# Within-chunk products with the values stationary, turned back through TensorE, and a reordered opening

## The chip, the core and the metric

One NeuronCore of a Trainium2 chip runs the whole program. Its engines work side by side, each through its own queue in order, and wait for each other at semaphores: TensorE (PE in the profile, its weight loads PEld), VectorE (DVE), ScalarE (ACT), GpSimd (POOL) and SyncE (SP), which here only issues DMAs. The metric is the device time of one execution in microseconds (us).

## The reference

The program computes a gated linear attention over 768 steps for 4 batches of 8 heads with 40 elements each, and then two mixtures of experts over the 3072 tokens that come out of it. Only the attention is touched:

```python
for t in range(S):
    m_new = np.maximum(f_gate[:, :, t] + m, i_gate[:, :, t])
    f_stab = np.exp(f_gate[:, :, t] + m - m_new)
    i_stab = np.exp(i_gate[:, :, t] - m_new)
    C = f_stab * C + i_stab * (v_t outer k_t)
    n = f_stab * n + i_stab * k_t
    h_tilde, nq = C @ q_t, n . q_t
    y[:, :, t] = sigmoid(o_gate[:, :, t]) * h_tilde / max(abs(nq), 1)
```

Then `_moe_ref` (soft routing to 32 slots) and `_moe2_ref` (weights balanced in 8 rounds, all 8 experts on every token) follow.

## The kernel before

The attention is cut into 24 groups, each one chunk of 128 steps of one batch with its 8 heads; group i is batch i mod 4, chunk i div 4, so groups 0 to 3 are the first chunk. Everything is fp32; a product of fp32 operands shows as two matmul instructions. In the loop of `attention_pe` TensorE issues, in iteration i: `spread(i+2)` (L446, exponents of the decay, 2 x 512 columns into banks 0 and 1), `scores(i+1)` (L459, k against q into banks 2 and 3, the heads of a pair in the two row halves of the array), the logits of finished chunks (L484, L492), `across(i)` (L503, q against the state, from the second chunk on), `within(i)` (L511, the weighted scores as the stationary operand, the values and a column of ones moving, into bank 4), `share(i)` (L524, keys against weighted values for the state) and `turn_x(i-2)` (L474, transposes of the finished rows). In iterations 0 to 3 two filler products (`keep_busy`, L429) run too, and before the first spread six.

VectorE multiplies scores with the decay (`weigh`, L643), scales the product with the state (L663), adds the within-chunk product to it (L665), grows the state (L684) and normalizes (L691 to L699). Before that it works out the gates in three phases of columns: chunk 0, chunks 1 and 2, chunks 3 to 5 (`gates_scan`, L594 to L607, and `gates_split`). Phase 1 stands ahead of the first weighing, phase 2 behind the weighing of group 1. ScalarE takes the exponentials (`exps`, L378), copies the transposed rows (L386) and applies the sigmoid to the output gates, once for each phase of chunks (`open_gates`, L369, in iterations 0, 2 and 9); exponential and sigmoid each need their table loaded. GpSimd masks the decay (`mask`, L303), spreads the rows of a chunk over the heads (`spread_rows`, L344), fades the state (`fade_state`, L328), multiplies the gates in (`open_out`, L337) and weighs the values (`weigh_values`, L317), in its queue's order.

The order on each engine is written out by hand; nothing is planned by a scheduler. SyncE loads the gates' first chunk, group 0, the rest of the forget gate, the output gates of chunk 0, groups 1 to 3, the gate weights and the output gates of chunks 1 and 2, and then, as slots come free, group i+4 behind the products of group i, with one piece of the experts' weights each. What the attention leaves feeds the routing (L939 to L1049) and then the expert loops (L764 to L788, L1316), which the change leaves alone.

## Time and profile before

| | us |
|---|---|
| runs of the kernel before | 997.31, 998.69, 1002.69 (median 998.69) |
| the profiled execution | 998.44 |
| its span, first to last instruction | 996.7 |
| mean granted clock of TensorE | 0.989 of full speed |
| busy: TensorE, VectorE, ScalarE, GpSimd | 978.8, 522.9, 316.0, 173.1 |

Steps are counted against the profiled execution. Its time has 1.74 us outside the span. Matmuls are pipelined and their ends are modelled, so the duration of one matmul is longer than what it adds to a row of them: starts are compared with starts. "idle before" in brackets, and the engine and line behind the arrow, say how long the engine had stood still ahead of an instruction and what released it.

### The profile page before, as it was taken

What the parts mean: (1) busy time and instruction counts of PE and PEld (TensorE: products, weight loads), DVE (VectorE), ACT (ScalarE), POOL (GpSimd) and SP (SyncE); (2) the same over time, 40 slices, a digit from 0 to 9 for tenths busy, and PEclk for the clock granted to TensorE, in tenths of its full rate; (3) what the DMA queues carried; (4) which work ended last, traced back from release to release, by engine and by line L of the source; (5) the groups of instructions that cost most, each with busy time, mean ns of one, the idle gap of its engine ahead of it and who ended that gap; (6) DMA issues with size and microseconds to landing.
All of it is one profiled execution on the core that took longest, in us unless ns stands there. A gap on an engine that the chain in (4) does not pass through costs nothing.

```text
span 996.7 us, 19103 instructions
## 1 busy us (share of the span) xinstructions
PE 978.8 (98%) x7253; PEld 919.3 (92%) x7253; DVE 522.9 (52%) x1085; ACT 316.0 (32%) x645; POOL 173.1 (17%) x162
## 2 busy tenths in 40 slices
PE   5999999999999999999999999999999999999998
PEld 3688887579899999999999999999999999999997
DVE  4777775336564544544444444454444444444454
ACT  2335222023233333333333333333333333333332
POOL 3377752133004300030002002100300030000000
PEclk7999999999999999999999999999999999999999
DMA  6687769892000100100020002000200020000111
GB/s 172 193 254 211 198 214 332 311 315 76 1 1 16 59 0 0 54 22 0 0 74 0 0 0 74 0 0 0 74 0 0 0 74 0 0 1 21 40 39 60
DMA packets 23677, 71.95 MB, mean 72 GB/s; under 512 B 3600, under 2 KB 7440, under 8 KB 21584
## 3 DMA queue, kind: packets, MB, share of 16 engines
q1 hardware_dynamic: 23344, 70.94, 22.7%
q8 instruction: 30, 0.49, 0.2%
q10 hardware_dynamic: 288, 0.39, 0.1%
q14 instruction: 15, 0.12, 0.0%
HBM read 63.72 MB, written 3.93 MB: 68 GB/s over the span
## 4 chain that ended last, share of the span: by engine, by line
PE 96%; DVE 2%; DMA 1%; issue 0%; POOL 0%; SPq 0%; ACT 0%; DVEq 0%; POOLq 0%
PE bank L776 23%; PE bank L774 23%; PE bank L775 23%; PE bank L764 9%; PE bank L511 4%; PE bank L459 2%; PE bank L503 2%; PE bank L429 1%; PE bank L446 1%; DMA gate<-in_gates 1%; PE bank L1027 1%; PE bank L474 1%; PE bank L987 1%; PE bank L1006 1%; PE bank L524 1%; PE bank L484 1%
## 5 line engine op out<-in xcount | busy, mean ns | idle before, releaser
L788 DVE SCALAR_TENSOR_TENSOR h_lo<-bank,h_hi 128x384 fp32r<-128x384 f32 x512 | 285.4, 558 | 365.6 <-ACT h_hi L783 365.1
L775 PE MATMUL bank<-w_lo,h_hi 128*128 128x320 f32 x1536 | 475.1, 309 | 0.0
L776 PE MATMUL bank<-w_hi,h_lo 128*128 128x320 f32 x1536 | 474.7, 309 | 0.0
L774 PE MATMUL bank<-w_hi,h_hi 128*128 128x320 f32 x1536 | 474.7, 309 | 0.0
L783 ACT ACTIVATE h_hi<-bank 128x384 fp32r<-128x384 f32 x512 | 251.3, 491 | 511.1 <-PE bank L764 511.1
L774 PEld LDWEIGHTS bank<-w_hi,h_hi 128*128 128x128 f32 x1536 | 289.3, 188 | 0.0
L776 PEld LDWEIGHTS bank<-w_hi,h_lo 128*128 128x128 f32 x1536 | 289.2, 188 | 0.0
L775 PEld LDWEIGHTS bank<-w_lo,h_hi 128*128 128x128 f32 x1536 | 288.8, 188 | 0.0
L764 PE MATMUL bank<-cT,a_buf 128*128 (+1 forms) x512 | 174.4, 341 | 0.0
L764 PEld LDWEIGHTS bank<-cT,a_buf 128*128 128x128 f32 x512 | 96.0, 187 | 4.0 <-issue 3.8
L1316 DVE SCALAR_TENSOR_TENSOR acc<-bank,prob,acc 128x320 f32 (+1 forms) x171 | 92.5, 542 | 2.9 <-PE bank L776 2.9
L1294 POOL CAST w_hi<-raw 128x2560 fp32r<-128x2560 f32 x6 | 13.9, 2323 | 452.5 <-DMA raw<-in_m_w 452.5
L511 PEld LDWEIGHTS bank<-nat,wts 128*128 128x128 f32 x384 | 45.3, 192 | 2.5 <-issue 2.0
L511 PE MATMUL bank<-nat,wts 128*128 128x123 f32 x384 | 47.5, 277 | 0.0
L303 POOL TENSOR_SCALAR_AFFINE_SELECT decay<-decay 128x512 f32<-128x512 f32 x48 | 32.3, 696 | 57.7 <-ACT decay L378 57.6
L459 PEld LDWEIGHTS bank<-qk 40*128 40x128 f32 x384 | 24.9, 199 | 14.5 <-issue 8.4
L459 PE MATMUL bank<-qk 40*128 40x128 f32 x384 | 29.7, 297 | 5.7 <-DMA qk<-in_qk_t 5.7
L1296 POOL TENSOR_TENSOR w_lo<-raw,w_hi 128x2560 fp32r<-128x2560 f32 x6 | 34.5, 5756 | 0.5
L378 ACT ACTIVATE decay<-bank 128x512 f32<-128x512 f32 x48 | 26.0, 591 | 19.9 <-PE bank L446 9.2
L643 DVE TENSOR_TENSOR wts<-bank,decay 128x512 f32<-128x512 f32 x48 | 30.9, 685 | 1.8 <-PE bank L459 0.7
L386 ACT ACTIVATE xT<-bank 128x256 f32<-128x256 f32 x24 | 9.2, 382 | 69.2 <-PE bank L474 69.2
L429 PE MATMUL bank<-ones 128*128 128x256 f32 (+1 forms) x68 | 27.5, 537 | 2.3 <-DVE numden L667 1.3
(175 smaller groups left out, 481.5 us busy)
## 6 DMA issues: line engine op xcount, KB each, us to landing
s_w<-in_s_w SPq DMA_DIRECT2D x8, 1280.0 KB, 7.9
raw<-in_m_w SPq DMA_DIRECT2D x8, 1280.0 KB, 6.0
nat<-in_nat SPq DMA_DIRECT2D x24, 372.0 KB, 4.7
s_w<-in_s_w SPq DMA_DIRECT2D x16, 512.0 KB, 6.3
m_w<-in_m_w SPq DMA_DIRECT2D x8, 1024.0 KB, 15.2
qk<-in_qk_t SPq DMA_DIRECT2D x48, 160.0 KB
out<-acc SPq DMA_DIRECT2D x8, 480.0 KB, 2.8
s_w<-in_s_w SPq DMA_DIRECT2D x8, 256.0 KB, 6.4
```

What stands on the lines that cost most here:

```text
L303: pool.affine_select(out=decay[i % 2][:, a, :, :], in_=decay[i % 2][:, a, :, :], compare_op=ALU.is_ge, fill=0.0, base=0, pattern=[[0, PAIR ...
L429: pe.matmul(dst[:, 0:blocks * P], ones[:, :], ones[:, :].unsqueeze(1).to_broadcast([P, blocks, P]), start=True, stop=True)
L459: last = pe.matmul(ps_qk[a][:, n, :], now[rows, 1, n, :], now[rows, 0, n, :], start=True, stop=True)
L511: last = pe.matmul(bank[4][:, h * D1:(h + 3) * D1], wts[i % 2][:, h % 2, h // 2, :], nt[i % SLOTS][:, v1 - 3 * D1:v1], start=True, stop=True)
L764: pe.matmul(bank[6 + j % 2][:, 0:TB], a_buf[par][:, j * P:(j + 1) * P], cT[:, bass.ds(tb * TB, TB)], start=True, stop=True).then_inc(sem(" ...
L774: pe.matmul(dst, h_hi[j % HBUF][:, cols], w2_hi[par][:, j, :], start=j == 0, stop=False)
L775: pe.matmul(dst, h_hi[j % HBUF][:, cols], w2_lo[par][:, j, :], start=False, stop=False)
L776: last = pe.matmul(dst, h_lo[j % HBUF][:, cols], w2_hi[par][:, j, :], start=False, stop=j == FJ - 1)
L783: act.activation(h_hi[j % HBUF][:, :], bank[6 + j % 2][:, 0:TB], ACT.Relu).then_inc(sem("hi_done"), 1)
L788: dve.scalar_tensor_tensor(h_lo[j % HBUF][:, :], bank[6 + j % 2][:, 0:TB], 0.0, h_hi[j % HBUF][:, :].bitcast(F32), ALU.max, ALU.subtract). ...
L1296: pool.tensor_tensor(w2_lo[nxt][:, :, :], raw[nxt][:, :, :], w2_hi[nxt][:, :, :].bitcast(F32), ALU.subtract)\
L1316: dve.scalar_tensor_tensor(dst, bank[TPB * bank_par + ti][:, 0:DM], prob_flat[:, bass.ds(g * (NE + 1) + e, 1)], dst, ALU.mult, ALU.add).th ...
```

## The change

The within-chunk product is turned round. The values become the stationary operand, 64 columns for each head, and the weighted scores move through, 128 columns; the heads of a pair write to the lower and the upper 64 partitions of bank 4. The result has its elements on the partitions, so VectorE copies it to SBUF (`copy_turned`) and TensorE transposes it back in four pieces (`turn_back`), into bank 2, which is also the bank of the scores of the even heads. The scores of the next group wait for the sum that reads it. VectorE's work of a group is put in another order: weighing, scaling, copy, growing of the state, sum, normalizing. In the first chunk ScalarE copies sums and state (`copy_first`).

`spread` takes all 128 rows of the exponents with those of the other batches set to zero: ScalarE picks them (`pick_batch`, into one of two buffers) ahead of time. Group 4 is spread behind the shares of group 2.

The gates' phases move into the loop: phase 1 on VectorE behind the copy of group 0, its split on ScalarE (`split_gates`) and its last steps behind the copy of group 1; phase 2 is dealt out over iterations 2 to 6. The columns of the sums are turned in two parts, into bank 5 in iteration 2 and into bank 0 in iteration 6, with an exponential each (`exp_columns`). The sigmoids are in iterations 1, 3 and 9. The masks for pairs and parity are made ahead of the gates. The DMAs are reordered, there are nine fillers at the start for six, and one in iterations 0 to 3 for two. The functions of VectorE's gate work are cut into smaller ones of the same steps and are left out below.

```diff
     ps_qk = [shaped(bank[2 + a], PAIRS * T, "s (n t) -> s n t", t=T) for a in range(2)]
-    ps_intra = bank[4][:, 2 * D1:2 * D1 + H * D1].rearrange("t (h e) -> t h e", e=D1)
+    ps_vT = shaped(bank[4], PAIRS * T, "e (n t) -> e n t", t=T)
+    ps_intra = bank[2][:, :].rearrange("t (h e) -> t h e", e=LOW)[:, :, LOW - D1:LOW]
...
-        sp.wait_ge(sem("pads_zero"), 1)
-        load_group(0)
+        for i in range(2):
+            sp.wait_ge(sem("pads_zero"), i + 1)
+            load_group(i)
         load_gate(sp, 0, T, S)
+        sp.wait_ge(sem("pads_zero"), SLOTS)
+        load_group(2)
         load_o(0)
-        sp.wait_ge(sem("pads_zero"), SLOTS)
-        for i in range(1, SLOTS):
-            load_group(i)
+        load_group(3)
...
         for i in range(NG):
             if i + SLOTS < NG:
-                sp.wait_ge(sem("sums_ready"), i + 1)
+                sp.wait_ge(sem("within_done"), i + 1)
                 if i < NCS:
                     sp.wait_ge(sem("share_ready"), i + 1)
                 load_group(i + SLOTS)
+            if i == 0:
+                load_o(1)
+            if i == 2:
+                load_gate_weights()
             if i == 3:
                 load_o(2)
...
         for i in range(NG):
-            if i == 1:
+            if i == 2:
                 spread_rows(1)
...
+        def copy_first(i):
+
+            act.wait_ge(sem("sums_ready"), i + 1)
+            if i >= 1:
+                act.wait_ge(sem("num_scaled"), i)
+            act.activation(numden[:, :, :], ps_intra, ACT.Copy).then_inc(sem("sums_read"), 1)
+            act.wait_ge(sem("share_ready"), i + 1)
+            if i == 0:
+                act.wait_ge(sem("state_zero"), B)
+            for a in range(2):
+                rows = slice(LOW * a, LOW * a + D)
+                last = act.activation(state[i][rows, :, a, :], ps_state[rows, :, :], ACT.Copy)
+            last.then_inc(sem("state_ready"), 1)
+
+        def split_gates(p):
+
+            lo, hi = (c * T for c in PHASES[p])
+            act.wait_ge(sem("kinds"), 3)
+            act.wait_ge(sem("gate_c"), p + 1)
+            act.activation(cum_hi[:, lo:hi], gcum[:, lo:hi], ACT.Copy).then_inc(sem("cum_parts"), 1)
+            act.activation(cum_rest[:, lo:hi], gcum[:, lo:hi], ACT.Identity, scale=kind[:, 1:2], bias=sign[:, 3:4]).then_inc(sem("cum_parts"), 1)
+            act.wait_ge(sem("bias_parts"), 3 * p + 1)
+            act.activation(bias_hi[:, lo:hi], gi[:, lo:hi], ACT.Copy).then_inc(sem("bias_parts"), 1)
+            act.activation(bias_rest[:, lo:hi], gi[:, lo:hi], ACT.Identity, scale=kind[:, 3:4], bias=sign[:, 2:3]).then_inc(sem("bias_parts"), 1)
+
...
+        def pick_batch(i):
+
+            b, c = place(i)
+            if b == 0:
+                act.wait_ge(sem("rows_split"), 2 * over_phases(c) + 2)
+            if i == 0:
+                act.wait_ge(sem("batch_masked"), 1)
+            if i >= 2:
+                act.wait_ge(sem("cum_spread"), 2 * (i - 1))
+            act.activation(a_one[i % 2][:, :], a_rows[:, c * T:(c + 1) * T].bitcast(F32), ACT.Copy, scale=batch_mask[:, b:b + 1])\
+               .then_inc(sem("batch_picked"), 1)
+
...
+        def exp_columns(phase, src):
...
         load_gate(act, 1, 0, T)
         load_gate(act, 1, T, S)
+        pick_batch(0)
+        pick_batch(1)
         exps(0)
+        pick_batch(2)
         exps(1)
         for i in range(NG):
             if i >= 3:
                 copy_xT(i - 3)
+            if i == 2:
+                copy_first(i)
             if i + 2 < NG:
                 exps(i + 2)
-            if i == 0:
+            if i == 1:
+                split_gates(1)
+            if i + 3 < NG:
+                pick_batch(i + 3)
+            if i < B and i != 2:
+                copy_first(i)
+            if i == 1:
                 open_gates(0)
-            if i == 1:
-                act.wait_ge(sem("cols_turned"), 1)
-                act.activation(ea[:, 1:NC - 1, :].rearrange("p c (b h) -> p c b h", h=H),
-                               bank[5][:, 0:(NC - 2) * P].rearrange("p (c b k h) -> p c b k h", b=B, k=KINDS, h=H)[:, :, :, 0, :], ACT.Exp)\
-                   .then_inc(sem("ea_ready"), 1)
             if i == 2:
-                act.wait_ge(sem("cols_turned"), 2)
-                act.activation(ea[:, NC - 1, :].rearrange("p (b h) -> p b h", h=H),
-                               bank[5][:, 0:P].rearrange("p (b k h) -> p b k h", b=B, k=KINDS, h=H)[:, :, 0, :], ACT.Exp)\
-                   .then_inc(sem("ea_ready"), 1)
-                act.activation(eal[:, :, :], bank[5][:, P:P + (NC - 2) * BH // 2].rearrange("p (c h) -> p c h", h=BH // 2), ACT.Exp)\
-                   .then_inc(sem("eal_ready"), 1)
+                exp_columns(1, bank[5])
+            if i == 3:
                 open_gates(1)
+            if i == 5:
+                split_gates(2)
+            if i == 6:
+                exp_columns(2, bank[0])
...
         def spread(i):
 
-            b, c = place(i)
-            rows = slice(32 * b, 32 * b + 32)
-            if c == 0 and b == 0:
-                pe.wait_ge(sem("rows_split"), 2)
+            c = i // B
+            pe.wait_ge(sem("batch_picked"), i + 1)
+            if i == 0:
                 pe.wait_ge(sem("cum_placed0"), 1)
-            elif b == 0:
-                pe.wait_ge(sem("rows_split"), 2 * over_phases(c) + 2)
+            elif i % B == 0:
                 pe.wait_ge(sem("cum_placed"), c)
             for a in range(2):
                 if i >= 1:
                     pe.wait_ge(sem("exp_ready"), 2 * (i - 1) + a + 1)
-                pe.matmul(ps_cum[a], a_rows[rows, c * T:(c + 1) * T], cum_of[c % 2][rows, a * PAIRS:(a + 1) * PAIRS, :],
+                pe.matmul(ps_cum[a], a_one[i % 2][:, :], cum_of[c % 2][:, a * PAIRS:(a + 1) * PAIRS, :],
                           start=True, stop=True).then_inc(sem("cum_spread"), 1)
 
...
         def scores(i):
...
                     pe.wait_ge(sem("wts_ready"), 2 * (i - 1) + a + 1)
+            if i >= 2:
+                pe.wait_ge(sem("sums_read"), i - 1)
             for n in range(PAIRS):
                 for a in range(2):
...
         def within(i):
 
             pe.wait_ge(sem("wts_ready"), 2 * i + 2)
             pe.wait_ge(sem(f"nat_in{i % SLOTS}"), nat_landed(i))
-            for h in reversed(range(H)):
-                v1 = PAIRS * KW + (h + 1) * D1
-                last = pe.matmul(bank[4][:, h * D1:(h + 3) * D1], wts[i % 2][:, h % 2, h // 2, :],
-                                 nt[i % SLOTS][:, v1 - 3 * D1:v1], start=True, stop=True)
+            for n in range(PAIRS):
+                for a in range(2):
+                    end = PAIRS * KW + (2 * n + a + 1) * D1
+                    last = pe.matmul(ps_vT[LOW * a:LOW * a + LOW, n, :], nt[i % SLOTS][:, end - LOW:end], wts[i % 2][:, a, n, :],
+                                     start=True, stop=True)
+            last.then_inc(sem("within_done"), 1)
+
+        def turn_back(i):
+
+            pe.wait_ge(sem("vT_ready"), i + 1)
+            if i + 1 < NG:
+                pe.wait_ge(sem("wts_ready"), 2 * (i + 1) + 1)
+            for n in range(PAIRS):
+                last = pe.transpose(bank[2][:, n * P:(n + 1) * P], vT[:, n, :], ident[:, :])
             last.then_inc(sem("sums_ready"), 1)
 
         def share(i):
...
+        def turn_columns(phase, dst):
+
+            lo, hi = PHASES[phase]
+            n = hi - lo
+            pe.wait_ge(sem("gate_c"), phase + 1)
+            for c in range(lo, hi):
+                pe.transpose(dst[:, (c - lo) * P:(c - lo + 1) * P], gcum[:, c * T:(c + 1) * T], ident[:, :])
+            pe.wait_ge(sem("parity_ready"), 3)
+            pe.wait_ge(sem("lastcum_ready"), phase)
+            pe.matmul(dst[:, n * P:n * P + BH], par_mask[:, :, :].rearrange("p a d -> p (a d)"),
+                      lastcum[:, lo - 1:lo + 1, :].rearrange("p c j -> p (c j)"), start=True, stop=True).then_inc(sem("cols_turned"), 1)
+
         pe.wait_ge(sem("ones_ready"), 1)
-        keep_busy(pe, 6, bank[7])
+        keep_busy(pe, 9, bank[7])
         pe.wait_ge(sem("ident_ready"), 1)
         spread(0)
         scores(0)
         spread(1)
         for i in range(NG):
-            if i + 2 < NG:
+            if i == 7:
+                pe.wait_ge(sem("ea_ready"), 2)
+                pe.wait_ge(sem("eal_ready"), 2)
+            if i + 2 < NG and i != 2:
                 spread(i + 2)
             if i + 1 < NG:
...
             if i >= 7 and i % B == 3:
                 turn_logits((i - 7) // B)
             if i >= 1:
-                pe.wait_ge(sem("sums_read"), i)
+                pe.wait_ge(sem("vT_ready"), i)
+            if i >= B + 1:
+                pe.wait_ge(sem("inter_scaled"), i - B)
             if i == B:
-                pe.wait_ge(sem("ea_ready"), 2)
+                pe.wait_ge(sem("ea_ready"), 1)
                 pe.wait_ge(sem("eal_ready"), 1)
             if i < B:
-                keep_busy(pe, 2, bank[4])
+                keep_busy(pe, 1, bank[4])
             across(i)
+            if i == 6:
+                pe.wait_ge(sem("exp_ready"), 2 * (i + 3))
+                turn_columns(2, bank[0])
             within(i)
             share(i)
-            if i == 1:
-                pe.wait_ge(sem("gate_c"), 3)
-                for c in range(1, NC - 1):
-                    last = pe.transpose(bank[5][:, (c - 1) * P:c * P], gcum[:, c * T:(c + 1) * T], ident[:, :])
-                last.then_inc(sem("cols_turned"), 1)
             if i == 2:
-                pe.wait_ge(sem("ea_ready"), 1)
-                pe.transpose(bank[5][:, 0:P], gcum[:, (NC - 1) * T:NC * T], ident[:, :])
-                pe.wait_ge(sem("lastcum_ready"), 1)
-                pe.wait_ge(sem("parity_ready"), 3)
-                pe.matmul(bank[5][:, P:P + (NC - 2) * BH // 2], par_mask[:, :, :].rearrange("p a d -> p (a d)"),
-                          lastcum[:, :, :].rearrange("p c j -> p (c j)"), start=True, stop=True).then_inc(sem("cols_turned"), 1)
+                spread(i + 2)
+                turn_columns(1, bank[5])
             if i >= 2:
                 turn_x(i - 2)
+            turn_back(i)
...
+        def scale_across(i):
...
+            grow = ea[:, c, b * H:(b + 1) * H].unsqueeze(2).to_broadcast([P, H, D1])
+            dve.tensor_tensor(scaled[:, :, :], ps_inter, grow, ALU.mult).then_inc(sem("inter_scaled"), 1)
+
+        def copy_turned(i):
+
+            dve.wait_ge(sem("within_done"), i + 1)
+            if i >= 1:
+                dve.wait_ge(sem("sums_ready"), i)
+            dve.tensor_copy(vT[:, :, :], ps_vT).then_inc(sem("vT_ready"), 1)
+
         def sums(i):
 
+            if i < B:
+                return
+            dve.wait_ge(sem("sums_ready"), i + 1)
+            dve.wait_ge(sem("num_scaled"), i)
+            dve.wait_ge(sem("inter_scaled"), i - B + 1)
+            dve.tensor_tensor(numden[:, :, :], ps_intra, scaled[:, :, :], ALU.add).then_inc(sem("sums_read"), 1)
+
...
 
         weigh(0)
-        gates_split(1)
         for i in range(NG):
             if i + 1 < NG:
                 weigh(i + 1)
+            scale_across(i)
+            copy_turned(i)
...
-                   .then_inc(sem("lastcum_ready"), 1)
+                gates_scan(1)
+                shift_bias(1)
+                last_columns(1)
+            if i == 1:
+                rows_of_sums(1)
+                rows_of_biases(1)
+            if i == 2:
+                scan_max(2)
+                add_before(2)
             if i == 3:
-                gates_split(2)
+                shift_input(2)
+                shift_forget(2)
+            if i == 4:
+                scan_sum(2)
+                shift_bias(2)
+                last_columns(2)
+            if i == 6:
+                rows_of_sums(2)
+                rows_of_biases(2)
             if i >= 7 and i % B == 3:
                 keep_logits((i - 7) // B)
+            grow_state(i)
             sums(i)
-            grow_state(i)
```

## Rows read from the trace of the kernel before

**Rows 1.** The page: busy time of TensorE; the chain that ended last, by engine.

```profile
PE 978.8 (98%) x7253; PEld 919.3 (92%) x7253; DVE 522.9 (52%) x1085; ACT 316.0 (32%) x645; POOL 173.1 (17%) x162
...
PE 96%; DVE 2%; DMA 1%; issue 0%; POOL 0%; SPq 0%; ACT 0%; DVEq 0%; POOLq 0%
```

**Rows 2.** Timeline, TensorE (PE, weight loads PEld), one group: start, duration (us).

```profile
103.43 0.73 PE L446 MATMUL bank<-cum_of,a_rows 32*128 32x512 f32 x2
...
104.09 0.97 PEld L459 LDWEIGHTS bank<-qk 40*128 40x128 f32 x16 [0.36 <-issue]
...
104.09 1.16 PE L459 MATMUL bank<-qk 40*128 40x128 f32 x16
...
105.18 1.12 PE L503 MATMUL bank<-state,qk 104*128 104x123 f32 x8
...
106.14 1.98 PE L511 MATMUL bank<-nat,wts 128*128 128x123 f32 x16
...
108.05 0.39 PEld L524 LDWEIGHTS bank<-vw,nat 128*40 128x40 f32 x16
...
108.05 0.51 PE L524 MATMUL bank<-vw,nat 128*40 128x41 f32 x16
...
108.49 0.55 PE L474 MATMUL bank<-ident,x 128*128 128x128 f32 x3
...
108.97 0.29 PEld L446 LDWEIGHTS bank<-cum_of,a_rows 32*128 32x128 f32 x2 [0.20 <-issue]
```

**Rows 3.** The same timeline, VectorE (DVE).

```profile
104.27 0.17 DVE L691 SCALAR_TENSOR_TENSOR absden<-numden 128x8 f32<-128x8 f32 x1
...
105.64 1.29 DVE L643 TENSOR_TENSOR wts<-bank,decay 128x512 f32<-128x512 f32 x2
...
108.16 0.50 DVE L663 TENSOR_TENSOR scaled<-bank,ea 128x328 f32<-128x328 f32 x1 [1.23 <-PE bank L511]
...
109.11 0.66 DVE L684 TENSOR_TENSOR state<-bank,state_dec 40x164 f32<-40x164 f32 x2
```

**Rows 4.** Timeline of the opening, all engines.

```profile
11.41 1.10 PE L446 MATMUL bank<-cum_of,a_rows 32*128 32x512 f32 x2 [3.15 <-DVE cum_of L632]
...
18.92 0.75 DVE L594 TENSOR_TENSOR_SCAN gate<-gate,gate,gate 128x256 f32<-128x256 f32 x1 [7.66 <-DMA gate<-in_gates]
...
21.45 1.26 DVE L643 TENSOR_TENSOR wts<-bank,decay 128x512 f32<-128x512 f32 x2
...
22.86 2.08 PE L459 MATMUL bank<-qk 40*128 40x128 f32 x16 [5.66 <-DMA qk<-in_qk_t]
...
26.43 1.90 POOL L344 TENSOR_TENSOR cum_of<-m_rows,head_mask 128x1024 fp32r<-128x1024 f32 x1 [1.40 <-DVE a_rows L625]
...
45.38 1.28 ACT L369 ACT_TABLE_LOAD   x1
...
46.67 2.34 ACT L369 ACTIVATE x<-x 128x2560 f32<-128x2560 f32 x1
...
50.72 0.51 PE L524 MATMUL bank<-vw,nat 128*40 128x41 f32 x16
...
62.72 0.73 PE L446 MATMUL bank<-cum_of,a_rows 32*128 32x512 f32 x2
```

**Rows 5.** Stretches: busy time per engine, granted clock, DMA share, GB/s.

```profile
8.00:11.00 3.00, 0.26 (x1) 0.00 (x0) 2.90 (x9) 0.08 (x1) 0.00 (x0) 1.00 0.69 190
...
13.00:16.00 3.00, 2.74 (x19) 1.79 (x15) 0.00 (x0) 0.93 (x3) 1.07 (x3) 0.50 0.98 249
...
24.00:28.00 4.00, 4.00 (x14) 2.16 (x12) 3.96 (x8) 2.94 (x3) 2.60 (x3) 0.50 0.97 312
```

**Rows 6.** The longest pieces of the chain in order of time, one of them.

```profile
190.56 8.75 PE bank L1006 x128
```

**Rows 7.** Groups of instructions by line, 0 to 180 us: busy, mean ns.

```profile
L378 ACT ACTIVATE decay<-bank 128x512 f32<-128x512 f32 x48 | 26.0, 591 | 19.9 <-PE bank L446 9.2 <-DVE wts L643 5.8 <-POOL vw L317 4.7
...
L337 POOL TENSOR_TENSOR x<-scaled_num,x 128x320 f32<-128x320 f32 x24 | 20.6, 860 | 13.5 <-DVE scaled_num L699 13.5
```

143 lines of the change are left out of this document (90 added, 53 removed).

## The prediction

> **What bounds the kernel now.** I read the page first [rows 1]: TensorE is busy for 98% of the span, and 96% of the chain that ended last lies on it. That is an average, so the stretches come next. In the groups of the attention (the steady part, about 60 to 160 us) the timeline of one group [rows 2] shows TensorE passing from one step to the next without a gap: spread of the exponents from 103.43 to 104.09, scores to 105.18, products with the state to 106.14, within-chunk products (L511) to 108.05, shares to 108.49, transposes of x to 108.97. That is 5.54 us, of which L511 takes 1.91. VectorE has slack in it: it idles 1.23 us until L511 is done [rows 3]. The opening is bound otherwise. VectorE waits 7.66 us for the rest of the gates, until 18.92, with the first weighing queued behind, and TensorE 5.66 us for the second group's q and k, until 22.86 [rows 4]. Its clock falls meanwhile: granted 1.00 from 8 to 11 us, 0.50 from 13 to 16 and still from 24 to 28 (of the two levels 2.4 and 1.2 GHz the lower) [rows 5]. The middle and the expert loops are untouched and start from where the attention ends; I count their shift as rigid.
>
> **The part per group.** *Within-chunk products.* Before: 16 instructions (8 products, two passes each) fill 1.91 us, 119 ns each for 123 columns [rows 2]. After: 16 instructions of 128 columns, written alternately to the lower and upper 64 partitions. If the halves of the array work at the same time, this costs about half. Rows that bear on it: scores, two row halves, 128 columns, 16 instructions in 1.09 us (68 ns each) [rows 2]; L1006, four quarters of 32 columns side by side, 128 instructions of 320 columns in 8.75 us, 68 ns each [rows 6], where one at a time at L511's rate would cost 4.5 times that. Bounds: 0.87 us (L1006 makes 4 x 68/320 = 0.85 ns a column and instruction; 128 columns, 16 instructions, two at once) and 2.0 us (128/123 of 1.91, nothing in parallel). I take 1.0, between the first and scores, whose form is nearest.
>
> *Turning back.* Four transposes of 128 columns; three cost 0.48 us [rows 2], so four 0.62.
>
> *The copy on VectorE.* 128x512 out of PSUM: a weighing step of that shape takes half of 1.29, 0.65 us [rows 3]. It hides behind shares and transposes of x (0.92 us) if the weighing, 1.29, and the scaling, 0.50, are done before L511's successor is. They begin when normalizing ends, 1.37 us after it began [rows 3].
>
> *The new wait.* The turned result lies in the scores' bank, so scores of the next group wait until VectorE has read it. From the end of the transposes: 0.11 us of latency (L511 ends 108.05, L663 starts 108.16), 0.50 for the sum, some 0.07 back: 0.68 us, during which only spread (0.66 at most) runs. Queued behind that wait are all later steps of TensorE; on VectorE, the growing of the state (0.66) now stands ahead of the sum, and it waits for GpSimd's fading.
>
> The cycle, from scores to scores, is then 1.09 + 0.96 + 1.0 + 0.44 + 0.48 + 0.62 + 0.68 = 5.27 us: 0.27 less than now, though TensorE loses 0.9 us of products. Picking a batch's rows (ScalarE, under the 0.59 of an exponential of four times the columns [rows 7]; I take 0.35) hides in ScalarE's idle time, and if it did not, spread would start that much later; spread gets full rows for 32, which could save up to the 0.20 us that the weight load waits before L446 [rows 2], but the sum hides the saving. In two of four groups I expect less: where the spreading of rows on GpSimd (1.90 us [rows 4]) meets the normalizing, which then starts the weighing late, nothing is gained; where the logits are kept (two VectorE steps between copy and sum), 0.1 is lost. So four groups gain 0.27 + 0.27 + 0 - 0.1 = 0.4, bounds 0 and 1.5. Over the last 12 regular groups (scores 9 to 21) I take 2.0 off (bounds 0 and 4.5).
>
> **The opening, walked through.** I start from the same point, 11.4 us: nine fillers instead of six cover the 3.15 us pause before the first spread [rows 4], so first scores run at full clock, and the first weighing no longer waits for the gates (some 13.5 instead of 21.45). But the gates' second part is now issued behind group 1, 692 KB; at 249 GB/s [rows 5] 2.8 us, so it lands near 21.7 (bounds 18.9, 22.9). From there VectorE and ScalarE set the pace:
> - The scan and its steps (2.5 us, from 18.92 to 21.45 now [rows 4]) and two small ones end at 24.9; normalizing 26.2; weighing of group 2, 27.5; its copy 28.2; rows 29.2.
> - ScalarE waits for those rows to pick batch 4, then copies group 1's sums and state (1.1, estimated from the VectorE copy rows): 30.7. Only then comes the first sigmoid with its table load (1.28 plus 1.2, half of the second sigmoid's 2.34 [rows 4]): 33.2.
> - GpSimd's gating of group 0 waits for it (0.86 [rows 7]) and blocks the weighing of values (about 0.8) and the spreading of rows (1.90): 36.8. TensorE's spread of group 4 waits there; with the column transposes, x and the turn back 2.4 us: 39.2.
> - ScalarE: copies 1.1, table load 1.28, exponentials 2 x 0.55, pick: 43.1. TensorE pauses 3.9 us. Spread, scores, filler, within end at 46.8, where now group 3's products end at 50.72 [rows 4]: a lead of 3.9 us.
> - Group 3 turned back 48.3. ScalarE copies, loads the table, takes the second sigmoid (2.34), copies xT, reloads, exponentials of group 6: 56.0. GpSimd masks and fades: 57.5. VectorE can grow the state only then, and sum: 58.7. Scores of group 6 wait for that sum; another 4.6 us and the iteration ends at 63.3, where now the next spread starts at 62.72 [rows 4]. The lead is gone: +0.6 (the landing of the gates moves it one to one: -2.2 to +1.8).
> - Groups 6 and 7 carry the last rows (two steps, 1.2 us) between copy and sum, the column transposes (0.6) and the logits: +1.6 more.
> - After TensorE's pause of 3.9 us I expect the lower clock, as behind the pause of 3.15. In the kernel before it was still at 0.50 in a stretch in which TensorE was busy for all of 4.00 us [rows 5]; 4 us of work at half speed cost +2.0 (bounds 0, if the clock holds, and 4.0, if it falls twice).
>
> Hidden at no cost: masks made before the gates land (VectorE idle, 4 us; if that cover were gone, about 1 us), and the loads moved on SyncE's queue: o of phase 1 and the gate weights now stand behind the loads of groups 4 and 6, which wait for products and shares as before and are issued four groups ahead; the gate weights are needed in group 6. Without that lead, each load's time to landing would show. The third sigmoid (group 9) delays fading once: +0.3. At the end, groups without shares or spread have nothing to hide copy and sum: +0.5.
>
> **The sum** against the profiled execution (span 996.7, time 998.44; the median of the runs is 998.69, 0.25 more): 0.6 + 1.6 + 2.0 - 2.0 + 0.3 + 0.5 = +3.0, so 1001.5.
>
> **Two rules against the trace.** *Tables:* the reload from sigmoid to exponential shows as 1.28 us, and the sigmoid starts 0.01 us behind it (45.38 + 1.28, 46.67) [rows 4]. The Trainium skill (ScalarE: Activation LUTs, What ACT_TABLE_LOAD costs) adds a drain of 1.38 us to every switch; by that the four switches on the new path would add 5.5 us (an estimate from that page); the trace shows no such gap. *Modes:* weight loads of scores and spread wait 0.36 and 0.20 us where the rows in use change [rows 2]; shares, which change to half the columns, show no wait. The Trainium skill (TensorEngine Tiling (Array Packing), Key Properties) says that a change of tiling mode drains TensorE. By it the products would carry a gap of 0.2 to 0.4, and 1.0 would be 1.3; for shares the trace disagrees.
>
> **Rivals.**
> 1. *The lead is kept.* The second sigmoid does not reach the sums, because masking and fading of group 4 still fit beside TensorE's work, and the clock does not fall: the lead of 3.9 us stays, groups 6 and 7 cost the column transposes alone (0.6), the steady part gives 2.8: 998.44 - 3.9 + 0.6 - 2.8 + 0.8 = 993.1. For it: the first groups' products end some 10 us earlier than now. Against it: every step of the walk is a wait in the program.
> 2. *Slower: the clock falls more than once.* Between 26 and 43 us TensorE works in pieces of under 3.5 us; each further fall costs 2.0, and two more give 1005.5. It decides from the second fall on.
> 3. *Slower: the halves do not overlap.* 2.0 instead of 1.0 us in some 18 groups: 1001.5 + 18 = 1019. Against it: L1006.
> 4. *Slower: VectorE becomes the bound.* Its steps fill 4.8 us of 5.3; if work on GpSimd stretches normalizing from 1.37 to 1.8 in every group, weighing, copy and sum end 0.43 later and a group takes 5.7, 0.16 more than now: +1.9 in place of -2.0, so 1005.4.
> 5. *Slower: table switches take longer than their load row.* If ScalarE lost as much again behind each of the four loads (1.28 [rows 4]), the path would be 5.1 longer: 1006.6. The rule on the drain, above, stands behind this one; no gap shows in the rows.
>
> **How the numbers follow.** Forecast 1001.5 (997 to 1003.7): 0.46. Rival 1: 0.22. Rival 2: 0.17. Rival 3: 0.06. Rival 4: 0.07. Rival 5: 0.02. A measurement of this kernel hardly tells 0.5% (5 us, so 993.7 to 1003.7) from no change. Faster is rival 1, 0.22; slower are rivals 2 to 5, 0.32; the rest, 0.46, is the forecast's own range. The range over all, 991 to 1008, leaves out rival 3 and the ends of rivals 1, 4 and 5.
>
> **What would show it.** The new products' 16 instructions in about 1.0 us; scores to scores near 5.3 us in plain groups, with VectorE's sum ending last ahead of scores; the second scan near 21.7; TensorE idle for about 4 us near 39 to 43 and its clock at 0.50 behind; scores of group 6 near 58.7, waiting for the sum. I am wrong if the sixth scores start before 55 us, if a group takes under 5.1 or over 5.6, or if the clock stays at 1.00.

## The result and the profile after

The changed kernel takes 1009.49 us (median of five, 1008.35 to 1009.56), the kernel before beside it 998.18: 1.0116 times as long, 95% interval 1.0102 to 1.013. The forecast was 1001.5 within 991 to 1008, so the time lies above the range. The profiled execution took 1009.56, with a span of 1007.8, 11.1 us more than before. Of all executions one, of 1987.78 us in the experiment with both sigmoids together, counts as slow and is left out.

The page has the shape of [rows 1]: TensorE is busy for most of the span, but the chain that ended last runs over it for 92% instead of 96%, and VectorE, "issue", ScalarE and GpSimd have come in.

```profile
PE 972.0 (96%) x7349; PEld 910.5 (90%) x7349; DVE 529.0 (52%) x1091; ACT 331.8 (33%) x690; POOL 173.8 (17%) x162
...
PE 92%; DVE 3%; issue 2%; ACT 1%; DMA 1%; POOL 1%; SPq 0%; DVEq 0%; POOLq 0%; ACTq 0%
```

One plain group in TensorE's timeline of the changed kernel, and VectorE's for its middle (start, duration, engine, line, what; in brackets the idle time before and who ended it). L525 are scores, L569 products with the state, L579 within-chunk products, L601 shares, L540 transposes of x, L589 the turn back, L510 spread:

```profile
89.71 1.16 PE L525 MATMUL bank<-qk 40*128 40x128 f32 x16 [0.22 <-DVE numden L840]
90.80 1.12 PE L569 MATMUL bank<-state,qk 104*128 104x123 f32 x8
91.86 1.09 PE L579 MATMUL bank<-wts,nat 128*64 128x128 f32 x16
92.78 0.48 PE L601 MATMUL bank<-vw,nat 128*40 128x41 f32 x16
93.19 0.55 PE L540 MATMUL bank<-ident,x 128*128 128x128 f32 x3
93.74 0.66 PE L589 MATMUL bank<-ident,vT 128*128 128x128 f32 x4
94.16 0.71 PE L510 MATMUL bank<-cum_of,a_one 128*128 128x512 f32 x2
95.08 1.16 PE L525 MATMUL bank<-qk 40*128 40x128 f32 x16 [0.22 <-DVE numden L840]
...
93.00 0.69 DVE L831 COPY vT<-bank 128x512 f32<-128x512 f32 x1 [0.36 <-PE bank L579]
94.44 0.50 DVE L840 TENSOR_TENSOR numden<-bank,scaled 128x328 f32<-128x328 f32 x1 [0.18 <-PE bank L589]
```

Against [rows 2, 3]: the products, 1.91 us before, are over in 0.92 up to the start of the shares (1.09 by their own row); copy and turn back lie where they were expected; scores wait 0.22 us for VectorE's sum. The group takes 5.37 us where it took 5.54. So the part that the change is about works. The time is lost elsewhere, and the starts of the scores tell where (us; after is on the left of each pair):

| stretch | after | before | difference | forecast |
|---|---|---|---|---|
| to group 7's scores | 70.45 | 63.38 | +7.1 | +0.6, +2.0 for the clock |
| from group 7's to group 9's | 13.89 | 12.05 | +1.8 | +1.6 |
| from group 9's to group 21's | 69.77 | 69.37 | +0.4 | -2.0, third sigmoid +0.3 |
| from group 21's to L1120 (L949) | 30.23 | 28.46 | +1.8 | +0.5 |

They add to 11.1, the whole difference of the spans; the middle and the expert loops are moved rigidly. The opening, in TensorE's timeline of the changed kernel:

```profile
33.97 0.51 PE L601 MATMUL bank<-vw,nat 128*40 128x41 f32 x16 [1.47 <-POOL vw L329]
36.52 1.19 PE L510 MATMUL bank<-cum_of,a_one 128*128 128x512 f32 x2 [2.04 <-issue]
...
38.89 1.06 PE L589 MATMUL bank<-ident,vT 128*128 128x128 f32 x4
43.67 1.22 PE L510 MATMUL bank<-cum_of,a_one 128*128 128x512 f32 x2 [3.72 <-ACT a_one L426]
44.82 2.08 PE L525 MATMUL bank<-qk 40*128 40x128 f32 x16
...
52.01 1.16 PE L525 MATMUL bank<-qk 40*128 40x128 f32 x16 [0.16 <-ACT numden L388]
...
56.72 0.52 PE L540 MATMUL bank<-ident,x 128*128 128x128 f32 x3 [1.17 <-ACT xT L436]
...
59.31 1.22 PE L510 MATMUL bank<-cum_of,a_one 128*128 128x512 f32 x2 [1.64 <-ACT a_one L426]
61.92 2.08 PE L525 MATMUL bank<-qk 40*128 40x128 f32 x16 [1.39 <-DVE numden L840]
...
70.45 1.16 PE L525 MATMUL bank<-qk 40*128 40x128 f32 x16 [0.22 <-DVE numden L840]
```

Scores take 1.16 us at 52.01 and 2.08 at 44.82 and at 61.92, with the same form; the turn back takes 1.06 at 38.89 and 0.66 at 93.74. The windows of the changed kernel (stretch and its length; busy time of PE, PEld, DVE, ACT, POOL; granted clock; DMA share; GB/s) have the clock beside it: at its lower level, 1.2 GHz, from 36 to 48 us and again from 60 to 68, where the kernel before had 1.00 throughout.

```profile
34.00:36.00 2.00, 0.47 (x16) 0.35 (x16) 1.97 (x2) 0.00 (x0) 2.00 (x1) 0.79 0.39 138
36.00:48.00 12.00, 7.76 (x33) 5.52 (x33) 2.88 (x7) 5.56 (x14) 4.72 (x8) 0.50 0.42 114
48.00:58.00 10.00, 8.33 (x106) 6.24 (x104) 7.14 (x15) 6.49 (x9) 3.07 (x3) 0.96 0.59 187
58.00:60.00 2.00, 0.69 (x2) 0.50 (x2) 0.00 (x0) 1.67 (x5) 1.45 (x3) 0.77 0.99 402
60.00:68.00 8.00, 6.61 (x54) 5.72 (x54) 4.14 (x11) 3.38 (x7) 5.53 (x8) 0.50 0.65 223
```

A mean of 0.79 from 34 to 36 us and of 0.77 from 58 to 60 says that the clock fell near 35.2 and near 59.1. So it was down before the pause of 3.72 us (group 4's spread takes 1.19 us at 36.52, and 0.71 at full clock, 94.16), and before the pause of 1.39 us (group 7's spread takes 1.22 at 59.31). It fell in the pauses of 2.04 and of 1.64 us, each of them behind a shorter one, of 1.47 and of 1.17.

### The profile page after: what moved, and what is told of

Same layout as the page of the kernel before. It is cut to its first block, busy times and chain, and to the rows that moved or that the text cites. A ratio compares the mean times of both kernels' runs of the same rounds, so it can differ in the third digit from the quotient of the medians.

```text
span 1007.8 us, 19464 instructions
## 1 busy us (share of the span) xinstructions
PE 972.0 (96%) x7349; PEld 910.5 (90%) x7349; DVE 529.0 (52%) x1091; ACT 331.8 (33%) x690; POOL 173.8 (17%) x162
## 4 chain that ended last, share of the span: by engine, by line
PE 92%; DVE 3%; issue 2%; ACT 1%; DMA 1%; POOL 1%; SPq 0%; DVEq 0%; POOLq 0%; ACTq 0%
PE bank L946 22%; PE bank L947 22%; PE bank L945 22%; PE bank L935 9%; PE bank L525 2%; PE bank L579 2%; PE bank L569 2%; PE bank L589 1%; DMA gate<-in_gates 1%; PE bank L1198 1%; DVE numden L840 1%; PE bank L540 1%; PE bank L1158 1%; PE bank L1177 1%; PE bank L495 1%
## 5 line engine op out<-in xcount | busy, mean ns | idle before, releaser
L525 PEld LDWEIGHTS bank<-qk 40*128 40x128 f32 x384 | 25.5, 199 | 20.2 <-issue 16.6
L315 POOL TENSOR_SCALAR_AFFINE_SELECT decay<-decay 128x512 f32<-128x512 f32 x48 | 33.2, 715 | 60.7 <-ACT decay L415 60.7
L525 PE MATMUL bank<-qk 40*128 40x128 f32 x384 | 29.7, 296 | 10.5 <-DVE numden L840 6.4
L579 PE MATMUL bank<-wts,nat 128*64 128x128 f32 x384 | 27.1, 285 | 0.0
L510 PE MATMUL bank<-cum_of,a_one 128*128 128x512 f32 x48 | 18.8, 472 | 7.9 <-ACT a_one L426 5.4
```

Of the source, the lines that this page charges most:

```text
L315: pool.affine_select(out=decay[i % 2][:, a, :, :], in_=decay[i % 2][:, a, :, :], compare_op=ALU.is_ge, fill=0.0, base=0, pattern=[[0, PAIR ...
L525: last = pe.matmul(ps_qk[a][:, n, :], now[rows, 1, n, :], now[rows, 0, n, :], start=True, stop=True)
L579: last = pe.matmul(ps_vT[LOW * a:LOW * a + LOW, n, :], nt[i % SLOTS][:, end - LOW:end], wts[i % 2][:, a, n, :], start=True, stop=True)
```

## The experiments

The theory after this reading: the clock fell twice, and each fall costs some 3 us. The rival: the chain over ScalarE and GpSimd sets the time, and the low clock only stretches what is waited for anyway. What lies behind L1120 takes 823.5 us in some profiles and 822.0 in others; the 1.5 us arise between L1220 and L1198 of the middle, and their cause was not followed. Kernels are therefore compared by the start of one step in their profiles, and by their times.

**All pauses of the opening filled.**

```
+    def hold_clock(pe, n, dst):
+        for _ in range(n):
+            pe.matmul(dst[:, 2 * P:3 * P], ones[:, :], ones[:, :], start=True, stop=True)
...
+            if i == 3:
+                hold_clock(pe, 15, bank[4])
             if i + 2 < NG and i != 2:
                 spread(i + 2)
```

and in the same way 5 and 8 in iteration 2, 4 in iteration 4, 6 and 5 in iteration 5.

> The changed kernel with short matmuls (128 columns, about 0.24 us each at full clock) put into TensorE's pauses of the opening: 5 ahead of group 2's shares, 8 ahead of group 4's spread, 15 ahead of group 5's, 4 ahead of x's transposes of iteration 4, 6 and 5 ahead of group 7's spread and group 6's scores. They compute nothing that is used and fill at most the pauses as the changed kernel shows them. Theory (the clock fell twice and each fall costs about 3 us): granted clock 1.00 from 8 us on, scores of group 4 in 1.1 us instead of 2.08, scores of group 6 near 58.5 instead of 61.92, scores of group 7 near 64 instead of 70.45; in all 6 us back, 1003.5 (1002 to 1005.5). Rival (the chain over ScalarE's table loads and GpSimd's masks sets the time, the clock only lengthens what is waited for anyway): the clock stays at 1.00 but scores of group 7 start within 1.5 us of 70.45, and the time is 1008 to 1009.5.

Measured: 1004.07 us, ratio 1.0069 (1.0052 to 1.0086). TensorE's timeline of this kernel (L515 spread, L530 scores) and its clock:

```profile
42.55 0.73 PE L515 MATMUL bank<-cum_of,a_one 128*128 128x512 f32 x2 [0.38 <-ACT a_one L426]
43.22 1.16 PE L530 MATMUL bank<-qk 40*128 40x128 f32 x16
...
48.53 1.16 PE L530 MATMUL bank<-qk 40*128 40x128 f32 x16 [0.16 <-ACT numden L388]
...
58.56 1.16 PE L530 MATMUL bank<-qk 40*128 40x128 f32 x16 [0.87 <-DVE numden L858]
...
63.93 1.16 PE L530 MATMUL bank<-qk 40*128 40x128 f32 x16 [0.22 <-DVE numden L858]
...
36.00:48.00 12.00, 11.55 (x113) 9.44 (x111) 5.10 (x10) 5.63 (x15) 6.28 (x9) 1.00 0.42 115
60.00:68.00 8.00, 7.77 (x112) 6.41 (x112) 6.24 (x14) 4.48 (x13) 6.67 (x10) 1.00 0.65 190
```

Group 7's scores start at 63.93 instead of 70.45: 6.5 us are the clock's by these two profiles, and the theory holds; by the medians of the times the fillers bring 5.4, since the profiled execution is the fastest of its four. The clock still fell once, near 23 us, and was back at 26.5, which I had not expected. Without the 6.5 us the opening costs 63.93 - 63.38 = 0.55 us, and the forecast had 0.6 for it. The rival holds in one stretch: from group 5's scores to group 6's it is 10.0 us with the clock up and 9.9 without; there the chain over the second sigmoid rules.

**Only the later pauses filled** (iterations 4 and 5).

> As the run with all fillers, but only those of iterations 4 and 5 (4 ahead of x's transposes, 6 ahead of group 7's spread, 5 ahead of group 6's scores), so that the first fall of the clock stays and the second is taken away. Theory (each fall counts by itself): the clock is 0.50 from 36 to 49 us as in the changed kernel, 1.00 from there on; scores of group 6 still near 61.9, scores of group 7 near 67.3 instead of 70.45; 1006.4 (1005.5 to 1007.5), about half of what all fillers bring. Rival (chain): no change, 1009 to 1009.5.

Measured: 1006.73 us, 1.0098 (1.0081 to 1.0115). TensorE's timeline:

```profile
36.60 0.70 PE L515 MATMUL bank<-cum_of,a_one 128*128 128x512 f32 x2 [1.39 <-issue]
...
37.86 0.60 PE L594 MATMUL bank<-ident,vT 128*128 128x128 f32 x4
...
61.95 1.16 PE L530 MATMUL bank<-qk 40*128 40x128 f32 x16 [0.77 <-DVE numden L852]
...
67.32 1.16 PE L530 MATMUL bank<-qk 40*128 40x128 f32 x16 [0.22 <-DVE numden L852]
```

The same start of group 6's scores as without fillers, and 5.37 us from there to group 7's instead of 8.53: the second fall costs 3.16 us. The first has the other 3.4, as the difference of two profiles; its rows are group 5's spread (43.67 against 42.55) and the way from there to group 5's scores (8.34 against 5.98). This figure is the less sure one, since group 5's spread moves from profile to profile: it is at 42.18 in this run, with the program of the changed kernel up to there. Here the first fall came later, in the pause of 3.72 us itself (near 40.9, with 1.00 at 36.60), and the way from group 5's spread to its scores took 9.84 us. The falls count by themselves.

**Both sigmoids together.**

```
             if i == 1:
                 open_gates(0)
+                open_gates(1)
...
-            if i == 3:
-                open_gates(1)
```

> The changed kernel with the second sigmoid of the output gates put right behind the first on ScalarE (iteration 1 instead of 3). It stands then in ScalarE's idle 7.8 us from 32.2 to 40.0, if its load has landed by about 36, and one sigmoid of 2.34 us and two table loads of 1.28 us leave the chain ahead of group 6's exponentials. Theory (chain and clock together): group 6's exponentials near 52.5 instead of 57.89, scores of group 6 near 57.5 instead of 61.92, no pause of over 1 us in iterations 4 and 5, so the clock stays up there: 4.4 us of the chain and 3.1 of the second fall, 1002 (1001 to 1004). If only the chain counts: 1005. If the load lands late, copies of group 2 behind it start late: no gain or up to 1 us worse.

Measured: 1.009 (1.0062 to 1.0119), about 1006; the three runs lie far apart, from 1003.38 to 1008.02 us. ScalarE's and TensorE's timelines:

```profile
35.54 2.34 ACT L381 ACTIVATE x<-x 128x2560 f32<-128x2560 f32 x1 [3.07 <-DMA x<-in_o_nat]
...
51.21 1.07 ACT L415 ACTIVATE decay<-bank 128x512 f32<-128x512 f32 x2
...
57.74 2.08 PE L524 MATMUL bank<-qk 40*128 40x128 f32 x16 [2.20 <-DVE numden L839]
```

The sigmoid lies in ScalarE's idle time, group 6's exponentials start at 51.21 and its scores at 57.74. Of the 4.2 us, 2.6 arise between group 5's scores and group 6's, by the edit; 1.6 were there at group 5's spread (42.07), before the edit can act on it. I had said that no pause of over 1 us would be left. One of 2.20 stayed: the sum now stands behind VectorE's gate steps of the last phase (54.28 to 56.49) and the growing. The clock fell again behind it (scores 2.08), and 2.7 us more were not saved (8.07 from group 6's scores to group 7's, for 5.37).

**Logits kept ahead of the copy.**

```
             scale_across(i)
+            if i >= 7 and i % B == 3:
+                keep_logits((i - 7) // B)
             copy_turned(i)
```

and taken out where it stood, ahead of the growing.

> The changed kernel with the keeping of the logits (two VectorE steps of 0.28 us) moved ahead of the copy of the products instead of behind it. In the changed kernel TensorE's transposes of x wait 0.98 us for it in such a group, and scores to scores take 6.22 us against 5.37 in a plain group. Theory: these groups fall to 5.5 to 5.6 us; four of them give 2.6 us back and the one at the end up to 0.6: 1006.5 (1006 to 1007.5). Rival (the wait only moves to the copy, and from there to the turn back): no change, 1009 to 1009.5.

Measured: 1006.76 us, 1.0093 (1.0076 to 1.0109). First VectorE and TensorE in such a group of the changed kernel, behind "..." the same in this run:

```profile
104.73 0.69 DVE L831 COPY vT<-bank 128x512 f32<-128x512 f32 x1 [0.44 <-PE bank L579]
105.34 0.28 DVE L809 TENSOR_TENSOR lmax<-lmax,bank 128x128 f32<-128x128 f32 x1
105.53 0.28 DVE L810 COPY logit<-bank 128x128 f32<-128x128 f32 x1
105.96 0.52 PE L540 MATMUL bank<-ident,x 128*128 128x128 f32 x3 [0.98 <-DVE logit L810]
...
106.89 0.28 DVE L810 COPY logit<-bank 128x128 f32<-128x128 f32 x1
107.22 0.69 DVE L831 COPY vT<-bank 128x512 f32<-128x512 f32 x1
107.40 0.55 PE L540 MATMUL bank<-ident,x 128*128 128x128 f32 x3
```

Transposes of x wait 0.98 us for the kept logits in the changed kernel, and not here. These groups take 5.44 us instead of 6.22; some is lost again behind (5.89 in one next group). From group 8's scores to L1120 it is 103.5 us instead of 106.2: 2.7 back.

**Rows spread first on GpSimd.**

```
+            if i == 1:
+                spread_rows(1)
+                weigh_values(i + 1)
+                open_out(i - 1)
+                continue
```

> The changed kernel with another order on GpSimd in iteration 1: the spreading of the rows of groups 4 to 7 first, then the weighing of group 2's values, and the gating of group 0's output, which waits for the first sigmoid, last. The theory on the opening says that the rows wait for nothing but GpSimd's queue (they are there at 28.4 us, the spreading starts at 33.87): spread of group 4 starts near 33 instead of 36.52, group 2 is turned back by 36 instead of 39.95, group 5's spread starts near 40 instead of 43.67, and everything behind is 3.5 us earlier (2.5 to 4.5, with both falls of the clock still there): 1006 (1005 to 1007). Rival (the sigmoid and its table load set the time, whatever stands on GpSimd): spread of group 4 stays near 36, 1009.

Measured: 1006.57 us, 1.0079 (1.0062 to 1.0096). Spread of group 4 starts at 34.23 instead of 36.52 and that of group 5 at 39.84 instead of 43.67, scores of group 7 at 67.69 instead of 70.45. Both falls of the clock stay, and a third comes: group 7's products take 1.98 us at 77.58 (from group 8's scores to group 9's it is 7.97 us instead of 6.21). So GpSimd's queue did hold the rows up: group 4's spread now stands right behind TensorE's own shares. The pause ahead of group 5's spread (3.72) is the same as ever, it belongs to ScalarE's copies, table load and exponentials.

**The two halves in turn.**

```
-            for n in range(PAIRS):
-                for a in range(2):
+            for a in range(2):
+                for n in range(PAIRS):
```

> The changed kernel with the within-chunk products in another order: the four pairs of the lower half of the partitions first and then the four of the upper half, instead of alternating. Theory (two products overlap only where neighbours in the queue write to different halves): the 16 instructions take 1.9 to 2.0 us instead of 1.02 to 1.05, scores to scores 6.3 in place of 5.37, and with 20 groups or more paying it the time is 1028 to 1032. Rival (the products are short for another reason, the 128 columns or the 64 rows of output, and overlap has no part in it): 1.05 us as before, 1009.5.

Measured: 1020.6 us, 1.0223 (1.0203 to 1.0244), 11 us more than the changed kernel. Products and shares of one group:

```profile
95.12 1.25 PE L579 MATMUL bank<-wts,nat 128*64 128x128 f32 x13
96.11 0.27 PE L601 MATMUL bank<-vw,nat 128*40 128x41 f32 x2
96.21 0.38 PE L579 MATMUL bank<-wts,nat 128*64 128x128 f32 x2
96.32 0.27 PE L601 MATMUL bank<-vw,nat 128*40 128x41 f32 x2
96.43 0.27 PE L579 MATMUL bank<-wts,nat 128*64 128x128 f32 x1
96.54 0.47 PE L601 MATMUL bank<-vw,nat 128*40 128x41 f32 x12
```

Products and shares end 1.89 us after the products began, instead of 1.40, and a group takes 5.85 instead of 5.37. Overlap is real, and it depends on the order; but my price was twice too high. The shares, which also write to one half each, begin beside the last products, and the 13 products up to 96.11 took 76 ns each, not the 119 of [rows 2], so products of the two halves overlapped in this order too. The Trainium skill (TensorEngine Tiling (Array Packing), Key Properties) has it that different tiles of the array work independently; these rows agree.

**Sum ahead of the growing in groups 4 and 5.**

```
+            if i < 6:
+                sums(i)
+                grow_state(i)
+            else:
+                grow_state(i)
+                sums(i)
```

> The changed kernel with VectorE's sum ahead of the growing of the state in groups 4 and 5 (as in the kernel before; from group 6 on it stays behind). In the changed kernel group 6's scores start at 61.92, 1.39 us after group 7's spread, because the sum stands behind the growing, and that behind GpSimd's fading at 60.47. Theory: the sum of group 4 ends near 58.3, scores of group 6 start when the spread ahead of them ends, near 60.5: 1.4 us back, and 0 to 1 more where the lower clock lasts shorter: 1008 (1007 to 1008.5). Rival (the growing is only moved, and the next step waits for it): 1009.5.

Measured: 1006.09 us, 1.007 (1.0052 to 1.0088). VectorE's sum runs at 56.86 and the growing at 59.73, where it waited 2.37 us for GpSimd's fading; scores of group 6 then start right behind the spread, and it is 16.9 us from group 5's spread to them instead of 18.25: the 1.4 expected (1.9 less behind group 5's scores, 0.6 more ahead of them, where the clock was low for longer). Of the other 2 us, 0.5 come from there to group 7's scores (a shorter fall), and 1.4 are not the edit's: group 5's spread itself came at 42.24 instead of 43.67, with the same program up to there. The opening varies by that much from one profile to the next.

**Everything together, twice.** First the rows first, the second sigmoid behind group 2's copies, sum and logits first, and fillers from iteration 3 on; then both sigmoids together, with the second load of the output gates issued right behind group 3, and fillers from group 0 on, the rest as in the first.

> Everything that the runs so far pointed to, together, in the changed kernel: rows spread first on GpSimd, the second sigmoid behind group 2's copies, the sum ahead of the growing in groups 4 and 5, the logits kept ahead of the copy, and short matmuls in what is left of the pauses (20 ahead of group 5's spread, 2 and 2 in iteration 5). Theory (the falls of the clock, the second sigmoid on the chain, the rows and the logits are separate costs that add): scores of group 6 near 53, 4 us or more ahead of the kernel before (57.84), groups as long as in it or 0.1 shorter, 1.8 lost at the end; 994 (991 to 998), faster than both. Rival (the opening has another limit, the loads or VectorE, that shows once these are gone): scores of group 6 not before 57, 998 to 1001.

Measured: 999.82 us, 1.0014 (1.0 to 1.0027); scores of group 6 at 58.78. Two things kept it from 53: the clock was low from 16 to 22, from 30 to 36 and from 46 to 50, and the second sigmoid now stood ahead of group 4's exponentials (group 5's spread at 44.39).

> The changed kernel with rows spread first, both sigmoids together with the load of the second output gates issued right behind group 3 (so that it lands by about 32 instead of 35.5), the sum ahead of the growing in groups 4 and 5, the logits kept first, and short matmuls in all pauses of the opening from group 0 on (1, 1, 3 ahead of scores 1, 2 and 3; 5 ahead of group 1's turn back; 15 ahead of group 5's spread; 2 and 2 in iteration 5). Theory: group 5's spread near 40 as with the rows first alone, scores of group 6 near 54.5, 3 us ahead of the kernel before, scores of group 7 near 60; the rest as in the run with everything: 995 (992 to 998). Rival (the loads set the opening: the second output gates push group 3's q and k back by their 1.3 MB, about 5 us at 270 GB/s): scores of group 3 near 34 instead of 30, and 999 or more.

Measured: 996.64 us, 0.9987 (0.9978 to 0.9997). Scores of group 6 start at 54.94 and those of group 7 at 60.84, 2.5 us ahead of the kernel before; the clock fell once only, near 25 us. It is 13 us faster than the changed kernel; against the kernel before, 0.1% is too little to call it faster.

**Fillers and logits.**

> The changed kernel with all fillers of the first run and the logits kept ahead of the copy. Theory (the clock in the opening and the wait of x's transposes for the logits are separate, each as measured alone: 5.4 and 2.7 us): 1009.5 - 8.1 = 1001.4 (1000.4 to 1002.5), the start of group 7's scores near 64, of group 21's near 149 (four logits groups shorter by 0.6 to 0.8 each, some of it lost again in the group behind). Rival (one hides the other): 1003 to 1004.

Measured: 1001.31 us, 1.0038 (1.0022 to 1.0054). In the times the two costs add as measured alone, and what is left is near the forecast's time; that is chance, since the forecast has 2.0 us for a fall in it. In the profile group 7's scores started at 65.94, not near 64: the opening was 2 us later already at group 4's (45.22 for 43.22).

**The control: pauses filled in the kernel before.** 9 fillers instead of 6 at the start, and 18 short ones ahead of group 1's scores.

> The kernel before with its own pauses of the opening filled: 9 fillers instead of 6 ahead of the first spread (pause of 3.15 us) and 18 short ones ahead of group 1's scores (pause of 5.66 us), so that its clock, 0.50 from 11.4 to 28 us, stays up. Theory (a low clock costs only where TensorE is on the chain; there VectorE's gate work is, until group 0's products start at 28.44): group 0's products start within 1 us of 28.4, and the time changes by 0 to -1 us: 997 to 998. Rival (the low clock costs the kernel before as much as the changed one, so that the comparison of the two does not hang on it): group 0's products 3 us earlier, 995.

Measured: 999.33 us, 1.0004 (0.9995 to 1.0014). TensorE's timeline (L459 scores, L511 products, L429 fillers):

```profile
22.14 1.16 PE L459 MATMUL bank<-qk 40*128 40x128 f32 x16 [0.95 <-DVE wts L645]
...
25.05 1.94 PE L511 MATMUL bank<-nat,wts 128*128 128x123 f32 x16
...
33.31 3.67 PE L429 MATMUL bank<-ones 128*128 128x512 f32 x4 [4.14 <-DVE numden L669]
```

The products of group 0 do start 3.4 us earlier, against my expectation, and the gain is lost at the next wait for VectorE, 4.14 us where it was 1.28. VectorE reads group 0's sums at 32.77 in this run and at 33.37 in the kernel before, so the low clock of [rows 5] cost the kernel before 0.6 us at most, and the end sees nothing of it. The control is not a clean one: behind the longer wait the clock fell again (the fillers at 33.31 take 3.67 us, and 1.98 at 33.91 in the kernel before), and group 1's products, on TensorE's own way there, started 1.1 us later (36.82 for 35.73). Falls cost the changed kernel 6.5 us, because there TensorE's work lies on the chain between ScalarE's waits.

## Why the prediction was wrong, by its own steps

- **The opening's walk: right.** The second scan started at 20.61 (21.7 expected), the first sigmoid ended at 32.20 (33.2), the rows were spread at 36.41 (36.8), group 2 was turned back at 39.95 (39.2), group 5's spread started at 43.67 (43.1), the lead was lost through the second sigmoid and the sum as described, and with the clock up the rest is 0.55 us (0.6). That it fits to a tenth is luck: group 5's spread moves by over 1 us between profiles of the same program.
- **The clock: the step that failed.** The sum had one fall after the pause near 39 to 43 and 4 us of work at half speed, 2.0. The pause came (3.72 us), but in the profiled execution the clock had fallen before it, and it stayed low from 35.2 to 48.8 us. The work from group 4's spread to the turn back of group 2 took 3.43 us at 0.50 (36.52 to 39.95), and 1.86 in the run with the later fillers, where the clock was at 1.00 there (36.60 to 38.46); the work behind the pause up to group 3's products took 5.17 (43.67 to 48.84), and 2.82 with all fillers (42.55 to 45.37). So it cost 1.6 us ahead of the pause, which the sum has at nothing, and 2.4 behind it; 3.4 of that are left at group 6's scores, as the run with all fillers came to group 4's spread 0.4 later. And there was a second fall, of 3.2, in the pauses of 1.17 and 1.64 us of iterations 4 and 5, which the walk itself contained: it put ScalarE's second sigmoid and reload there. Rival 2 named the mechanism and priced a fall too low. It is 4.5 us of the miss by the profiles (6.5 for 2.0), 3.4 by the times (5.4 for 2.0).
- **Groups 6 and 7: right in size, in part by luck**, 1.8 for 1.6. With the logits first 13.89 becomes 13.29, so 0.6 of it is the wait of the next point, for which 0.1 was counted; the last rows and the column transposes cost 1.2, less than their terms.
- **The group's cycle: right but for 0.1.** 5.37 for 5.27; products 1.0 as taken, turn back and copy at their prices. VectorE did not become the bound, and the groups where GpSimd spreads rows gained as much as the others (5.37).
- **The logits' group: wrong.** 0.1 was counted for two VectorE steps between copy and sum. The transposes of x wait for the kept logits, and these now stand behind a copy that waits for the products; it is 0.62 in each group that keeps logits. Undone, 2.7 us over the attention. Besides, the text's own terms came to 0.4 for four groups, 1.2 for twelve; it took 2.0 without a row for the rest. With the logits first the twelve groups take 68.09 us for 69.37 before, 1.3 less.
- **The third sigmoid: nothing** instead of 0.3: the four groups with it take 23.26 us and so do the next four.
- **The end: mis-sized**, 1.8 for 0.5. The two groups from 21's scores on take 5.37 and 5.38 us where they took 4.94 and 4.29, since copy, turn back and sum keep their length and less work covers them. That is read from rows; no run tried it. The kept logits have 0.4 of the 1.8 (29.84 us with the logits first, for 30.23).

```profile
159.48 1.16 PE L525 MATMUL bank<-qk 40*128 40x128 f32 x16 [0.22 <-DVE numden L840]
...
163.51 0.66 PE L589 MATMUL bank<-ident,vT 128*128 128x128 f32 x4 [0.32 <-DVE vT L831]
164.86 1.16 PE L525 MATMUL bank<-qk 40*128 40x128 f32 x16 [0.68 <-DVE numden L840]
```

- **Two rules.** Rival 5 did not come: the table load of 1.28 us at 29.64 is followed by its sigmoid at 30.93, and so at all four switches. By the drain that the Trainium skill (ScalarE: Activation LUTs, What ACT_TABLE_LOAD costs) adds there would be gaps; the rows have none. The products, which change to column halves, have no idle time in brackets ahead of them (91.86), but by their starts some 0.1 us shows: from the products with the state to them it is 1.06 us (90.80 to 91.86), and 0.96 where a full transpose comes next (72.46 to 73.42) and in [rows 2]. That is less than the 0.2 to 0.4 of the estimate, and as much as the cycle was off.

Left open: why the clock falls in the first 36 us in some profiles and not in others of the same opening, and the 1.5 us in the middle.

## What to carry to other kernels

When a change turns one long wait into several short ones, walk TensorE's pauses as a list and ask of each whether the clock holds behind it; price a fall by all the work at half speed on the chain until the clock is back, not by the stretch of one old row. A low clock costs next to nothing where another engine ends last (0.6 us at most in the control), and a few short matmuls in the pauses are a cheap way to find out. And when a step is put ahead of others on a queue, ask who waits for each of those behind it, on all engines: two steps of 0.28 us cost 0.62 us in every fourth group.

## What the runs showed of the hardware

The clock fell near 35.2 us, in a pause of 2.04 us behind one of 1.47, and near 59.1, in a pause of 1.64 behind one of 1.17; none of these is long by itself. With both sigmoids together it fell near 57.4, in a single pause of 2.20. Of two column halves, instructions of the next step overtake those of the busy half: shares began beside the last products when the halves came in turn, at 96.11, and products still started at 96.43.
